# Three groups of small matmuls laid out as array tiles in a fused attention and mixture-of-experts kernel

### Which function is being tuned?

```python
# x (8, 8, 512, 64), state (8, 8, 32, 64)
scores = scale * x @ state.T            # softmax over the 32 states
xread  = softmax(scores) @ state
scores2 = scale * state @ x.T           # softmax over the 512 tokens
sread  = softmax(scores2) @ x
rows = concatenate([xread, sread], axis=2)      # -> (4608, 512)
h = rows @ w_in; x2 = (h - tanh(h)) @ w_out     # 512 -> 2048 -> 512
logits = x2 @ w_gate                            # 512 -> 8
e = argmax(logits); gate = softmax(logits)[e]
out = gate * (relu(x2 @ w1[e]) @ w2[e])         # 512 -> 1024 -> 512
```

### Which lines change?

1. **Scores** (stage 3): instead of 16 matmuls that give the scores with tokens on partitions (weights: 128 x 128 of x turned; 64 columns), 8 matmuls of the form of `make_G` (weights: 64 x 32 of the states turned; 512 columns of x turned) give them with states on partitions. ACT copies them to `ST`. The exp over tokens (`exp_tokens`) reads `ST` instead of PSUM, and stage 4 turns ST to the token layout, which ACT now also copies (to `a`).
2. **sread** (stage 7): instead of 16 matmuls with 128 x 128 weights of x, 32 matmuls with 128 x 32 weights of `a2T` and 64 columns of x, each in one of four 32-column parts of the array. The softmax's inverse sums are applied to the rows of the result (`sreadN`, two ACT operations on 64 elements a partition), in place of `scale_E2` on 2 x 512. One transpose (`turn_sread`) and one copy (`sread_copy`) follow.
3. **Gate**: instead of 16 matmuls per batch of 8 columns with x2T as the weights, 4 matmuls with 128 x 32 weights (`w_gate`, filled with zeros beyond 8 columns) and 512 columns, one in each 32-column part; ACT copies the 512 columns to `LT`, 4 transposes turn them, and one DVE reduction adds the four parts.
4. **x2 turned in place**: the transposed blocks are written over `x2` itself; ACT's wait for the store of x2 now stands before the first such copy, at f = 4.
5. **Places**: the attention steps begin at f = 7 instead of 8, E2 is turned (stage 5) before `a` (stage 6), POOL's shift and normalize stand at f = 12 and 13 instead of 11 and 12, and stage 7 ends the batch before (f = 15) instead of opening its own (f = 0). All gate work is done by f = 7, `best_expert` stands at f = 8.

The core of the diff:

```diff
                 elif st == 3:
 
                     pe.wait_ge(xT_copied, 2 * b + 2)
-                    for c in range(C):
-                        o4 = ps[:, 6 + c // 2, 256 * (c % 2):256 * (c % 2) + 256].rearrange("p (r k n) -> p k r n", r=2, k=PAIRS)
-                        for pr in range(PAIRS):
-                            last = mm(o4[:, pr], xT[:, pr, P * c:P * (c + 1)],
-                                      stT[:, pr, :].rearrange("p (r n) -> p r n", r=2), True, True)
...
+                    for pr in range(PAIRS):
+                        for r in range(2):
+                            rows = slice(D * r, D * (r + 1))
+                            last = mm(ps[NS * pr:NS * (pr + 1), 6 + r, :], stT[rows, pr, NS * r:NS * (r + 1)],
+                                      xT[rows, pr, :], True, True)
...
                 else:
-                    pe.wait_ge(a2T_copied, b + 1)
-                    for pr in range(PAIRS):
-                        o = P0[:, PN * pr:PN * (pr + 1)].rearrange("p (r n) -> p r n", r=2)
...
-                            last = mm(o, x_nat[:, c, pr, :], v[:, pr], c == 0, c == C - 1)
+                    pe.wait_ge(A_lo_made, b + 1)
+                    for r in range(2):
                         for c in range(C):
+                            for pr in range(PAIRS):
+                                o = P * r + NS * pr
+                                last = mm(P0[NS * pr:NS * (pr + 1), D * r:D * (r + 1)], a2T[:, c, o:o + NS],
+                                          x_nat[:, c, pr, D * r:D * (r + 1)], c == 0, c == C - 1)
...
-            def gate_logits(n):
-                pe.wait_ge(x2T_copied, n + 1)
+            def gate_logits(t):
+
+                pe.wait_ge(x2T_copied, C * (t + 1))
                 for k in range(K):
-                    last = mm(P1[:, 0:E], x2T[:, k, :], wg[:, k, :], k == 0, k == K - 1)
+                    last = mm(P0[NS * k:NS * (k + 1), :], wg[:, k, :], x2T[:, :, k, :], True, True)
...
+            def turn_copy(t, i):
+
+                act.wait_ge(x2_turned, C * t + i + 1)
+                act.wait_ge(x2_stored, 16 * (t + 1))
+                nc.scalar.copy(x2T[:, i, :, :], ps[:, 6 + i % 2, :].rearrange("p (k s) -> p k s", k=K)).then_inc(x2T_copied, 1)
...
                 if t + 1 < B:
-                    if f == 11:
+                    if f == 12:
                         shift(t + 1)
-                    if f == 12:
+                    if f == 13:
                         normalize(t + 1)
```

More of the change, by code:

```diff
@@ L127, in attention_moe_kernel @@
         spare = sb("spare", [P, 1024], F32)
[L128 to L131 removed]
+        LT_buf = sb("LT", [P, 512], F32)
+        LT = LT_buf[:]
+        x2T_last = [th[:, i, :].rearrange("p (k s) -> p k s", k=K) for i in range(2)]
+        xe_raw = LT_buf[:]
+        sreadN = sb("sreadN", [P, 2, D], F32)
         staging = [Araw[:, 2048:3072], Araw[:, 3072:4096], spare[:]]
@@ L534, in _ @@
         def _(act):
-            def scale_E2(b):
-                act.wait_ge(r2_made, b + 1)
-                for gg in range(2):
-                    last = nc.scalar.mul(E2[:, gg, :], E2[:, gg, :], r2[:, gg:gg + 1])
-                last.then_inc(E2_ready, 1)
             def attn_stage(b, st):
-                act.wait_ge(stage_done, ST * b + st + 1)
+                act.wait_ge(stage_done, STAGES * b + st + 1)
                 if st == 0:
@@ L557, in attn_stage @@
-                    nc.scalar.activation(a, a, ACT.Exp, scale=SCALE).then_inc(a_exp, 1)
-                    act.wait_ge(m2_ready, b + 1)
-                    for gg in range(2):
-                        last = nc.scalar.activation(E2[:, gg, :], ps[:, 6 + gg, :], ACT.Exp, bias=m2[:, gg:gg + 1],
-                                                    scale=SCALE, accum_out=r2[:, gg:gg + 1])
-                    last.then_inc(E2_exp, 1)
+                    nc.scalar.copy(a.rearrange("p (b s) -> p b s", b=2), P01).then_inc(S1_copied, 1)
@@ new lines, in exp_tokens, with exp_states @@
+            def exp_tokens(b):
+                act.wait_ge(m2_ready, b + 1)
+                for gg in range(2):
+                    last = nc.scalar.activation(E2[:, gg, :], ST[:, gg, :], ACT.Exp, bias=m2[:, gg:gg + 1],
+                                                scale=SCALE, accum_out=r2[:, gg:gg + 1])
+                last.then_inc(E2_exp, 1)
+            def exp_states(b):
+                act.wait_ge(a_shifted, b + 1)
+                nc.scalar.activation(a, a, ACT.Exp, scale=SCALE).then_inc(a_exp, 1)
@@ L574, in make_G_hi, with sread_copy @@
+            def sread_copy(b):
+                act.wait_ge(sread_turned, b + 1)
+                if b == 0:
+                    act.wait_ge(table_written, 16)
+                nc.scalar.copy(sread[:, :, b * NS:(b + 1) * NS], P0[:, 0:P].rearrange("p (k n) -> p k n", k=PAIRS)
+                               ).then_inc(sread_copied, 1)
             def make_G_hi(b, nb):
@@ L921, in _ @@
             nc.vector.tensor_scalar(skip[:], tiles_f[:], -float(P), float(TOK), ALU.mult, ALU.add)
-            sums = [tiles_f[:], ends[:, 0, :], ends[:, 1, :], ends[:, 0, :]]
-            for step, a_, b_ in zip((1, 2, 4), sums, sums[1:]):
+            running = [tiles_f[:], ends[:, 0, :], ends[:, 1, :], ends[:, 0, :]]
+            for step, a_, b_ in zip((1, 2, 4), running, running[1:]):
                 nc.vector.tensor_copy(b_[:, 0:step], a_[:, 0:step])
                 link(nc.vector.tensor_tensor(b_[:, step:E], a_[:, step:E], a_[:, 0:E - step], ALU.add))
-            total = sums[-1]
+            total = running[-1]
             jes = [P, LOOKED, E - 1]
@@ L1102, in side_work @@
                     make_G(t, f)
-                if t > 0 and 4 <= f < 9:
-                    i = f - 4
-                    if i == 0:
+                if t == 0 and f == 5:
+                    pe.wait_ge(G_lo_made, NB)
+                    turn_sread(0)
+                if t > 0:
+                    if f == 4:
                         if t < B:
@@ L1161, in _ @@
                 last.then_inc(x2_turned, 1)
+            pe.wait_ge(ranks_read, B)
             pe.wait_ge(x2T_copied, C * B + 1)
-            pe.wait_ge(ranks_read, B)
-            for i, turned in enumerate((x2T, x2T_last)):
-                if i == 1:
-                    pe.wait_ge(x2T_last_copied, 1)
-                for k in range(K):
-                    last = mm(P1[:, i * E:(i + 1) * E], turned[:, k, :], wg[:, k, :], k == 0, k == K - 1)
-            last.then_inc(logits_done, SR // P)
-            pe.wait_ge(logits_copied, NT)
+            pe.wait_ge(x2T_last_copied, 1)
+            for k in range(K):
+                for i, turned in enumerate(x2T_last):
+                    last = mm(P0[NS * k:NS * (k + 1), P * i:P * (i + 1)], wg[:, k, :], turned[:, k, :], True, True)
+            last.then_inc(logits_done, 1)
+            turn_logits(B, PH[0], SR // P)
+            pe.wait_ge(logits_made, B + 1)
             ranks(B, SR // P)
```

323 lines of the change are left out of this document (178 added, 145 removed).

### What did one profiled run look like?

How to read it: one execution, slowest core, us unless ns; L and a number is a source line. 1 busy time by engine, 2 the same in 40 slices (tenths; PEclk the granted TensorE clock), 3 DMA queues, 4 the chain that set the end, 5 groups by cost and what they waited for, 6 DMA issues and landing times.

```text
span 1335.4 us, 20489 instructions
## 1 busy us (share of the span) xinstructions
PE 1268.9 (95%) x6762; PEld 1036.6 (78%) x6763; DVE 766.8 (57%) x1042; ACT 627.8 (47%) x1079; POOL 514.1 (38%) x378
## 2 busy tenths in 40 slices
PE   5899999999999999999999994899999999999996
PEld 4677787787877877878778883688888888888884
DVE  3598778778787787787887776323230005173500
ACT  3456555565565556555654452243433333343332
POOL 2143223333233233332332322345554445455543
PEclk8899999999999999999999997899999999999998
DMA  8200200302103003011030013423331115154311
GB/s 250 64 19 0 64 3 1 64 3 52 15 0 65 3 0 65 2 40 25 1 95 1 33 64 99 146 73 125 110 103 39 39 47 169 51 185 132 99 34 37
DMA packets 74655, 80.71 MB, mean 60 GB/s; under 512 B 52063, under 2 KB 52063, under 8 KB 73570
## 3 DMA queue, kind: packets, MB, share of 16 engines
q1 hardware_dynamic: 55506, 59.80, 16.1%
q0 software_dynamic: 7568, 20.03, 4.5%
q10 hardware_dynamic: 11520, 0.09, 0.4%
HBM read 61.70 MB, written 19.49 MB: 61 GB/s over the span
## 4 chain that ended last, share of the span: by engine, by line
PE 82%; DVE 9%; DMA 3%; ACT 2%; issue 2%; POOL 1%; ACTq 0%; SPq 0%; DVEq 0%; POOLq 0%
PE ps L962 74%; PE ps L1217 2%; DVE u L866 2%; DVE u L859 2%; PE ps L1180 1%; DVE u L863 1%; DVE u L868 1%; PE ps L1030 1%; DMA sread<-x_rows,take 1%; PE ps L979 1%; DMA take<-expert_tokens 1%; DVE m L755 1%; DVE G L779 1%; PE ps L1008 1%; PE ps L1000 1%
## 5 line engine op out<-in xcount | busy, mean ns | idle before, releaser
L962 PE MATMUL ps<-W,A 128*128 x1872 | 448.5, 395 | 3.0 <-ACT A L683 1.3
L962 PEld LDWEIGHTS ps<-W,A 128*128 128x128 f32 x1872 | 347.4, 189 | 73.9 <-issue 4.2
L472 POOL TENSOR_TENSOR g_lo<-u,g_hi 128x512 fp32r<-128x512 f32 (+1 forms) x144 | 184.9, 1284 | 441.3 <-ACT g_hi L595 410.8
L962 PE MATMUL ps<-wout,g_hi 128*128 128x512 f32 x1088 | 340.2, 394 | 0.5 <-POOL g_lo L472 0.5
L962 PEld LDWEIGHTS ps<-wout,g_hi 128*128 128x128 f32 x1088 | 204.7, 188 | 44.4 <-POOL g_lo L472 1.1
L962 PE MATMUL ps<-A,G 128*128 128x512 f32 x768 | 211.1, 410 | 2.9 <-DVE u L868 2.9
L962 PE MATMUL ps<-wout,g_lo 128*128 128x512 f32 x544 | 212.7, 391 | 0.0
L866 DVE COPY_PREDICATED u<-big,th 128x512 f32<-128x512 uint8 (+1 forms) x144 | 182.3, 1266 | 23.1 <-DVE u L863 22.8
L851 DVE CAST W<-xn 128x1024 fp32r<-128x1024 f32 x28 | 20.4, 729 | 303.1 <-PE ps L962 303.0
L962 PEld LDWEIGHTS ps<-A,G 128*128 128x128 f32 x768 | 136.6, 191 | 54.4 <-issue 26.8
L859 DVE SCALAR_TENSOR_TENSOR u<-u 128x512 f32<-128x512 f32 (+1 forms) x144 | 126.8, 881 | 64.4 <-ACT u L587 64.0
(11 more groups left out here) (148 smaller groups left out, 1350.0 us busy)
## 6 DMA issues: line engine op xcount, KB each, us to landing
xn<-in_moe_w SPq DMA_DIRECT2D x32, 512.0 KB
xn<-in_x SPq DMA_DIRECT2D x32, 256.0 KB
x_rows<-xx SPq DMA_DIRECT2D x8, 1024.0 KB
spare<-in_moe_w SPq DMA_DIRECT2D x16, 512.0 KB
sp<-in_moe_w SPq DMA_DIRECT2D x16, 512.0 KB
win<-in_moe_w_in SPq DMA_DIRECT2D x4, 1024.0 KB, 12.0
Araw<-in_moe_w_out SPq DMA_DIRECT2D x6, 512.0 KB, 6.4
spare<-in_moe_w_out SPq DMA_DIRECT2D x2, 512.0 KB, 6.5
```

Of the source, the lines that this page charges most:

```text
L472: nc.gpsimd.tensor_tensor(g_lo[:, c % GR, 0:n], u[:, c % 2, 0:n], g_hi[:, c % GR, 0:n], ALU.subtract).then_inc(g_lo_made, 1)
L962: return nc.tensor.matmul(o, l, r, start=start, stop=stop)
```

### How long did it take before?

| what | value |
|---|---|
| median of 3 runs | 1339.59 us (1335.41 to 1341.26) |
| the profiled execution, its own time | 1337.07 us |
| its span, first to last instruction | 1335.4 us |
| mean granted TensorE clock | 0.978 of full speed |
| PE busy | 1268.9 us, 95% |
| DVE, ACT, POOL busy | 766.8 us (57%), 627.8 us (47%), 514.1 us (38%) |
| DVE's four operations of a chunk, means | 0.88 + 0.66 + 1.27 + 0.66 = 3.5 us |
| ACT's four of a chunk, means | 0.57 + 0.57 + 0.58 + 0.61 = 2.3 us |
| POOL's g_lo of a chunk, mean | 1.28 us |

### What was expected?

PE was taken to bound the dense phase. Seven batches 39.2, t = 8 0.9, start 3.9 and 1.5, end -0.5 sum to 45.0 us; 1337.07 becomes 1292.1, with 2.5 for the median 1294 us, range 1281 to 1314.

### What happened to the run time?

Run time went down by 4.5%.

The changed kernel took **1276.64 us** (median of 4 runs, 1276.25 to 1278.91), the kernel before 1338.44 in the same series: ratio 0.955, interval 0.9527 to 0.9573. Its profiled execution had an own time of 1278.91 us and a span of 1277.2, against 1337.07 and 1335.4.

The account below looks back on a forecast made before the run.

Parts of the forecast that it names:

- The scores: Stage 3 on PE: eight matmuls of make_G's form take 1.1 us instead of 3.49, a gain of 2.4 us a batch.
- the gate: Gate on PE: 1.1 us plus 0.4 for four transposes instead of 3.24, a gain of 1.7 us a batch.
- rival 3: ACT's first turned copy at f = 4: the store of x2 becomes the wait and the change loses beyond 20 us; 2%.
- Rival 4: sread at its lower bound and no new waits: 0.6 + 1 us more a batch, about 1283; 6%.
- The waits of the chain: PE's waits on the softmax steps: about 1.1 us a batch in place of 0.9, net -0.2 us.
- its first operation collides with POOL: DVE's chunk 13: its first operation takes 2.26 us instead of 0.88 beside POOL, so the chunk ends at 20.4 to 20.9.
- the wait for chunk 13: PE wants DVE's chunk 13 for `first_product(15)` at 20.3 us after the scores: a wait of 0.1 to 0.6 us.
- that for A's low part: After stage 7, A's low part is there at 25.1 to 25.4 us: PE waits 0.5 to 0.8 us.
- The size of sread: Stage 7 on PE: 64 narrow records take 1.7 us (bounds 1.1 and 7.0) instead of 3.5, gain 1.7 a batch.
- the first product: Start of the kernel: the first product comes at 38.1 us instead of 41.95, a gain of 3.9 us.
- the first chunks: Start of batch 0: shorter sread in chunk 0, where PE later waits for DVE anyway, a gain of 1.5 us.
- The end of the dense phase: Last gate: records shrink from 1.97 to about 0.9 us, but copies, transposes and the reduction are waited for: -0.5 us.

Follow-up runs that it names:

- x5: The changed kernel with sread's 64 records reordered, eight in a row in one quarter of the array before the next: 1290.06 us, ratio 0.9650.
- x6: The changed kernel with sread in 64 matmuls (128 records) of 32 columns in place of 32 of 64: 1282.11 us, ratio 0.9579.
- x12: The changed kernel itself, unaltered, measured again in a second series: 1279.97 us, ratio 0.9565.

### Why was the prediction wrong, and where it was right?

The reading of what bounds the kernel held: what PE no longer does came off the time. The scores (2.4 forecast, 2.47 measured) and the gate (1.7; 1.74 in the trace, 1.9 when undone) were right, and so was the store (rival 3): ACT's L613 waits for PE's transposes alone, 1.1 us each. Rival 4, with its 6%, is what happened, and with what lies below the batches it came out further down than its 1283.

Two steps failed, in the same direction:

- **The waits of the chain**, "1.1 us, in place of the 0.9 before". Most of the schedule written ahead is in the trace: with the scores' end at 0 the exp over tokens ended at 5.2, POOL's shift at 12.5 (12.4 forecast), the exp over `a` at 13.6 (13.6), the sums at 15.7 (15.5). What failed is "its first operation collides with POOL": I put on DVE a delay that fell on POOL, which started 0.1 us later, and took the price from one row as a constant. With it go the wait for chunk 13 and that for A's low part, which was there at 23.9 instead of 25.1 to 25.4. What stayed is `a` at 19.8 instead of 18.9, a wait of 0.15. That is 0.95 us a batch, 6.7 in all.
- **The size of sread**, "Taken: 1.7 us", measured 1.03. I divided the cost of a full weight load by four and laid 64 of them end to end, although make_G showed loads of different quarters within one slice. x5 and x6 show that the loads of different quarters don't add up. 0.7 us a batch, 4.7 in all.

Together 11.4 of the 12.7 us between 45.0 and 57.7. The wait of 0.7 us in t = 7 of the kernel before, for `u`, also went. At the start the sum of two terms was near, 6.2 instead of 5.4, but that is luck, as their parts were not: the first product gained only 1.4, as PE waits 5.28 us before stage 5 where it had waited 5.39 before make_G, with the clock down behind it; the first chunks gained 4.8, a part of which may be the clock, as said above. The scores of the start, too, "at the lower clock" in the prediction, ran at a granted clock of 0.67 on average (15.63 to 21.07). In another profiled execution of the changed kernel (that of x12) the first product stood at 38.43, near the 38.1 of the forecast, and yet t = 1 began at 119.57, against 119.65 here: the first product is not what sets the end of that batch. The end of the dense phase lost 1.5 instead of 0.5, since I hadn't counted that the gate there now waits for the last copy of DVE (0.9 us) before its first record.

The range failed with them. Both ends together, 45.0 + 11.4, give 1280.7 for a profiled execution, where 1278.91 was measured; I added 2.5 us for the median, as before it stood that much above its profiled execution, and here it stands 2.3 below. With 4.8 us for this alone, a range with rival 4 in it had to begin some 5 us lower than 1281.

### What carries over to other kernels?

Small float32 matmuls with few weight columns go in turn over the quarters of the array, next to each other in the program: 64 of them took 1.03 us, against 2.34 quarter by quarter and 3.49 with full weights. A collision of two engines is to be priced from who starts first and from what is left of that operation, and only then laid into the chain. Where PE's work gets thinner, in a row of tiny matmuls as much as in a wait, look at the granted clock behind it before costing the edit by its own records.

### What did the hardware show unexpectedly?

- The granted clock fell to the lower level at the end of a group of 32 full-array float32 records of 8 columns (3.84 us, PE without a gap), at a price of some 1.6 us a batch, at times 3.2. Behind 16 and 16 in two chunks it stayed at 1.00. With 32 columns in each it fell behind some groups and not behind others. The Trainium skill (TensorE: Matmul & The Clock Gate, What's actually happening) has the clock follow how busy PE has been; PE was busy all through here, with records that stream little.
- The same wait of 2.25 us was followed by the lower level in one batch (0.52) and not in the next: 86.0 or 84.3 us from one schedule.
- 128 records of 32 columns with their weight loads passed in 1.24 us, 9.7 ns each.
- A DVE operation on two elements took 1.25 us instead of 0.10, held by a POOL operation; the chunk's COPY_PREDICATED was held in 81 of 82 chunks, 0.79 to 1.67 us instead of 0.75.
